# Attention and two expert layers: the order of turned blocks in slot 1, and of one key split

## What was changed

In slot 1 of a pair that has blocks for the third bank, the turning phase now begins with the tile's first block, low and high half, and takes the third bank's low halves behind it; the other slots keep their order. In slot 1 the semaphore `low_thirds` is raised twice: behind the tile's first block (its high half), and by the last low half of the third bank. ScalarE's second exponential of the slot waits for the first of the two; TensorE's own high halves of the third bank wait for the second. In the other slots `low_thirds` is now raised by the last low half of the third bank in place of the tile's first low half. And GpSimd splits the second pair's key tails ahead of the first pair's second batch of scalings, in place of behind it; for all other pairs the order stays.

```diff
--- before.py
+++ after.py
@@ -232,7 +232,7 @@
         for at in range(pairs + 2):
             for s in range(slots):
                 if has_third(at, s) and turned_index(at, s) is not None:
-                    low_third_phases += 1
+                    low_third_phases += 2 if s == 1 else 1
                     low_third_count[at, s] = low_third_phases
                 for kind, there in (("kq", has_kq(at, s)), ("rest", has_rest(at, s)), ("x", has_rest_product(at, s))):
                     if there:
@@ -443,8 +443,10 @@
                 normalise(g, 0)
                 if g + 1 < pairs:
                     split_keys(g + 1, 0, KA, 0, main)
+                if g == 0:
+                    split_keys(g + 1, 0, TAILS, main, half)
                 normalise(g, 1)
-                if g + 1 < pairs:
+                if 0 < g < pairs - 1:
                     split_keys(g + 1, 0, TAILS, main, half)
                 normalise(g, 2)
                 if g + 1 < pairs:
@@ -526,7 +528,7 @@
 
                 return nc.tensor.transpose(out, source[rows(u), :], ident[rows(u), rows(u)])
 
-            def turn_phase(i, thirds, third_done, low_third_phase):
+            def turn_phase(i, thirds, third_done, low_third_phase, tile_first):
 
                 pair, j = i // key_tiles, i % key_tiles
                 if j == 0:
@@ -545,16 +547,24 @@
 
                 count = len(thirds)
                 for n in range(len(tiles) + count):
-                    if n < count:
-                        third_half(n, 0)
+                    if tile_first:
+                        third = n - 1 if 1 <= n <= count else None
+                        tile = 0 if n == 0 else n - count
                     else:
-                        if n == count and i > 0:
+                        third = n if n < count else None
+                        tile = n - count
+                    if third is not None:
+                        low_third = third_half(third, 0)
+                        if third == count - 1:
+                            low_third.then_inc(low_thirds, 1)
+                    else:
+                        if tile == 0 and i > 0:
                             pe.wait_ge(t_out[0], i)
-                        low_half = tile_half(n - count, 0)
-                        if n == count and thirds:
-                            low_half.then_inc(low_thirds, 1)
+                        low_half = tile_half(tile, 0)
                     if n < len(tiles):
                         high_half = tile_half(n, 1)
+                        if n == 0 and tile_first:
+                            high_half.then_inc(low_thirds, 1)
                         if n == len(tiles) - 1:
                             high_half.then_inc(t_done[1], 1)
                     else:
@@ -684,7 +694,7 @@
                         multiply_rest(at - 1, at, s)
                     thirds, third_done = third_blocks(at, s, at)
                     if i is not None:
-                        turn_phase(i, thirds, third_done, low_third_count.get((at, s)))
+                        turn_phase(i, thirds, third_done, low_third_count.get((at, s)), s == 1 and bool(thirds))
                     elif thirds:
                         turn_blocks(third_ps, thirds, third_done)
                     if at == 0:
@@ -955,7 +965,7 @@
                     if at < pairs:
                         exponentials(at, s, 0)
                         if s == 1 and at >= 2:
-                            act.wait_ge(low_thirds, low_third_count[at, s])
+                            act.wait_ge(low_thirds, low_third_count[at, s] - 1)
                         exponentials(at, s, 1)
                     if at == 0 and s == 1:
                         act.wait_ge(first_turned, 5)
```

## What the kernel has to compute

```python
# q, k, v: (4, 8, 1152, 64) float32, 32 heads in all
q_pool = q.reshape(B, H, S // 2, 2, D).mean(axis=3)      # 576 queries for each head
scores = scale * q_pool @ k.transpose(0, 1, 3, 2)        # 576 x 1152
scores = scores - max(scores, axis=-1)
attn = exp(scores)
attn = attn / (sum(attn, axis=-1) + 1e-9)
x = attn @ v
# then _moe_ref (SoLU layer, 2304 tokens) and _moe2_ref (8 experts, top 1)
```

## The kernel as it stood

| | us |
|---|---|
| median of 3 runs | 1006.14 (1005.59 to 1006.89) |
| the profiled execution, its own time | 1004.82 |
| its span in the trace | 1002.8 |
| TensorE busy | 981.1 (98%) |
| VectorE busy | 702.4 (70%) |
| ScalarE busy | 611.1 (61%) |
| GpSimd busy | 448.9 (45%) |

### Profiler output for the unedited kernel

The page is one execution under the profiler, slowest core; times in us unless marked ns, Lnnn a source line. Parts: engine busy times, 40 slices in busy tenths (PEclk is TensorE's granted clock), DMA queues, the critical chain, the costliest instruction groups (busy, mean ns, idle before and its releaser), DMA issues.

```text
span 1002.8 us, 24575 instructions
## 1 busy us (share of the span) xinstructions
PE 981.1 (98%) x8598; PEld 715.2 (71%) x8598; DVE 702.4 (70%) x1543; ACT 611.1 (61%) x1358; POOL 448.9 (45%) x525
## 2 busy tenths in 40 slices
PE   8899999999999999999999999989999999999997
PEld 5566666666666666557788888877888888888885
DVE  5888888888888889854799998989756324133111
ACT  5788888888888888755733443463855444244221
POOL 4877877777888777632222221161212111111101
PEclk9999999999999999999999999989999999999999
DMA  5544444444444445125000000145766615111100
GB/s 142 132 106 110 110 111 110 108 111 111 114 113 102 108 115 151 26 85 179 22 22 22 22 22 22 63 169 188 260 236 205 222 43 194 51 43 34 44 22 2
DMA packets 102321, 101.59 MB, mean 101 GB/s; under 512 B 50926, under 2 KB 71406, under 8 KB 102064
## 3 DMA queue, kind: packets, MB, share of 16 engines
q1 hardware_dynamic: 96976, 88.07, 30.0%
q0 software_dynamic: 4000, 11.28, 3.5%
q10 hardware_dynamic: 1216, 0.59, 0.2%
HBM read 74.73 MB, written 11.27 MB: 86 GB/s over the span
## 4 chain that ended last, share of the span: by engine, by line
PE 49%; ACT 1%; DVE 1%; issue 0%; DMA 0%; POOL 0%; POOLq 0%; DVEq 0%; ACTq 0%
PE wide_ps L988 10%; PE wide_ps L990 10%; PE wide_ps L989 10%; PE o_ps L990 5%; PE o_ps L988 5%; PE o_ps L989 5%; PE t_ps L1469 2%; PE t_ps L1352 1%; PE wide_ps L1427 1%; DMA x_in<-token_rows,source_rows 0%; PE wide_ps L1487 0%; ACT junk_sq L1884 0%; ACT w_split L1943 0%; DVE x_lo L1743 0%; POOL x_lo L1267 0%
## 5 line engine op out<-in xcount | busy, mean ns | idle before, releaser
L424 POOL TENSOR_SCALAR probs<-probs,shares,recips 128x576 f32<-128x576 f32 x286 | 232.4, 829 | 65.5 <-DVE recips L727 65.5
L886 ACT ACTIVATE probs<-wide_ps,lows 128x576 f32<-128x576 f32 x288 | 211.0, 737 | 57.2 <-DVE lows L701 53.8
L701 DVE TENSOR_REDUCE lows<-wide_ps 128x1 f32<-128x576 f32 x288 | 204.6, 750 | 8.5 <-PE wide_ps L580 4.2
L626 PE MATMUL pv_ps<-pt,values 128*64 128x512 f32 x576 | 155.4, 618 | 0.5 <-DVE pt L734 0.3
L1286 POOL DMA_INDIRECT out<-junk,target_rows x25 | 29.5, 1179 | 253.8 <-ACT junk L2014 253.5
L734 DVE COPY pt<-t_ps 128x512 f32<-128x512 f32 x144 | 99.2, 689 | 45.7 <-PE t_ps L527 42.7
L527 PE MATMUL t_ps<-ident,probs 64*128 64x64 f32 x2304 | 123.8, 227 | 0.2 <-DVE pt L734 0.2
L527 PEld LDWEIGHTS t_ps<-ident,probs 64*128 64x128 f32 x2304 | 104.1, 139 | 22.5 <-issue 17.9
L1837 DVE TENSOR_TENSOR y_lo<-t_ps,y_hi 128x512 fp32r<-128x512 f32 x50 | 32.2, 684 | 92.4 <-ACT y_hi L2007 92.4
L1572 DVE SCALAR_TENSOR_TENSOR junk<-x_rows,emb 128x512 f32<-128x512 f32 x128 | 94.5, 791 | 0.1
L881 ACT COPY pt<-t_ps 128x512 f32<-128x512 f32 x144 | 84.7, 588 | 15.9 <-PE t_ps L527 15.8
(11 more groups left out here) (303 smaller groups left out, 2303.7 us busy)
## 6 DMA issues: line engine op xcount, KB each, us to landing
w_raw_e<-in_moe_w SPq DMA_DIRECT2D x60, 512.0 KB, 5.4
k_raw<-in_k SPq DMA_DIRECT2D x32, 256.0 KB, 2.9
q_raw<-in_q SPq DMA_DIRECT2D x30, 256.0 KB, 4.2
qt_hi<-qx_hi SPq DMA_DIRECT2D x60, 128.0 KB, 2.9
qt_lo<-qx_lo SPq DMA_DIRECT2D x60, 128.0 KB, 2.7
token_rows<-x_rows SPq DMA_DIRECT2D x18, 256.0 KB, 2.0
values<-in_v SPq DMA_DIRECT2D x32, 128.0 KB, 2.7
values<-in_v SPq DMA_DIRECT2D x64, 64.0 KB, 2.7
```

The costliest lines, as they stand in the source:

```text
L424: nc.gpsimd.tensor_scalar(where, where, raises[:, par, s, c:c + 1], recips[:, par, s:s + 1], ALU.mult, ALU.mult).then_inc(norm_done if c e ...
L626: last = nc.tensor.matmul(pv_ps[rows(h), :], values[pair % 2][:, h, j, :], pt[i % 2][:, :, h * main // 2:(h + 1) * main // 2], start=(j == 0),
L701: nc.vector.tensor_reduce(lows[:, g % 2, s, c:c + 1], s_ps[c][:, :, 0:part], AX.XY, ALU.max, negate=True).then_inc(low_done[c], 1)
L886: nc.scalar.activation(two_halves(probs(g, s)[:])[:, :, columns(c)], s_ps[c][:, :, 0:part], ACT.Exp, bias=lows[:, g % 2, s, c:c + 1], scal ...
```

## A guess before measuring

TensorE was taken as the attention stage's limit. Gains of 2.8 us and 1.0 us made 3.8 us, less 0.5 us for refilled gaps: 1006.1 - 3.3 = 1002.8 us, between 1001.2 and 1005.0 us.

## Measured

Faster: a run takes 0.62% less time than it did.

The changed kernel takes 999.79 us (median of 6, 998.83 to 1000.38), the kernel before in the same rounds 1005.8 us (1005.05 to 1006.89). The ratio is 0.9938 with an interval of 0.9926 to 0.9951: 6.0 us less, where 3.3 us had been forecast. The profiled execution took 999.27 us, against 1004.82 us before.

A forecast was written before the change was run, and what follows sets the result against it.

The forecast's parts named there:

- two stops: Attention stage, TensorE: the late scores in slot 1 of 14 pairs, 2.8 us, and the second pair's split wait, 1.0 us.
- The stop in slot 1: Slot 1 of 14 pairs: ScalarE's second exponential follows its predecessor at once, 0.17 to 0.25 us a pair, 2.8 us.
- the phase of turns keeps its length: Slot 1's turning phase: turning the tile's first block first leaves the phase as long as before; no time counted.
- The head of the second pair: TensorE's 1.38 us stop for the tails' split goes, 0.3 to 0.4 us returns as a new wait; 1.0 us left.
- Taking 0.5 us off for the stages behind: Expert stages, a TensorE chain, pass on most of the 3.8 us; 0.5 us is lost to gaps that refill.
- no instruction is added: Slot 1's new order of turns and shorter wait were said to add no instruction; no time counted.
- The way to a slower kernel: Slot 1: ScalarE's copy of the tile before comes 0.25 us late in most pairs, adding 3.5 us: 1008.6 us; slower 0.03.

## Looking back

### Why the prediction was right about its two stops and wrong in its sum

The forecast was 3.3 us less, the measured change 6.0 us. The main cause, the largest of several, is the shorter hold of ScalarE in slot 1, the second of the nine score tiles of a pair of heads, where its second exponential now waits for fewer of TensorE's turns (transposes). With everything of the change but that early wait the kernel took 1001.97 us, with it 999.79 us: 2.2 us, or 2.5 us if each is taken against the kernel before of its own rounds (1005.5 and 1005.8 us). In the traces it is 2.33 us over 13 pairs, 0.18 us a pair, which is what the profile before showed as the exponential's wait (2.5 us over 14).

**The stop in slot 1.** I had forecast that the exponential would follow its predecessor at once, at 0.17 to 0.25 us a pair, 2.8 us in all. It did, and the idle time of ScalarE (0.18 us), not the longer one of TensorE's weight load (0.25 us), is its worth. In sum the pairs gained 0.25 us each, 3.24 us, because of a term that the sum didn't have. (At 0.18 us in 14 pairs the forecast term of 2.8 us measures 2.5 us.)

**The missing term: the semaphore's raise in the other slots.** This step failed: I had written that the phase of turns keeps its length, and put nothing down for it. But TensorE waits on its own semaphore before it turns the third bank's high halves, and in slots 0, 2, 3, 5, 6 and 8 the change lets the third bank's last low half raise it, one turn earlier. With that moved alone the last scores came 0.89 us earlier, 0.07 us a pair; the kernel took 1005.03 us against 1005.89 us (ratio 0.9983 to 1.0001). The diff shows it; it was read as bookkeeping.

**The head of the second pair.** Forecast: TensorE's 1.38 us stop for the key tails goes and 0.3 to 0.4 us come back where the first tile is turned, 1.0 us net. The trace shows a new stop of 0.37 us there and 1.20 us net; with GpSimd's new order alone it was 1.13 us, and the kernel took 1004.44 us against 1005.5 us. The term was right to 0.2 us, and its working less so: GpSimd idled 0.27 us for the tails, not 0.15 us, and its last scalings ended at 26.89 + 9.64 = 36.53 us, not 36.16 us; TensorE came later too.

**What the sum left out at that stop: the clock.** In three of the five traces of kernels that still have the 1.38 us stop, the granted clock falls from 1.00 to 0.50 of full speed behind it, at 33.2 to 34.9 us, for 3.4 to 6.8 us; in the three traces without the stop it stays at 1.00 there. So do the executions: with the tails split early the mean granted clock was 0.993 or more in all 21 executions of three kernels; of the kernel before, 9 of 20 and 10 of 21 had 0.992 or less, and took 1.0 to 1.1 us longer (1006.06 against 1005.11 us, 1006.51 against 1005.37 us). With GpSimd's order moved alone the time fell by 0.7 us against the executions at the higher clock and by 1.1 us against all. The trace of the kernel before is one without the fall, which fits that the traces differ by 5.5 us where the medians differ by 6.0 us. How the fall comes to cost 1 us is open: in the traces it took 0.4 to 0.5 us from the lead in the second pair where it lasted 6.8 us and nothing where it lasted 3.4 us, and two of the three have a longer stretch at 0.50 near 670 us as well (10.2 us in place of 6.8 us).

**Taking 0.5 us off for the stages behind, and "no instruction is added".** Both steps failed, the first in its sign. The attention passed on 4.14 of its 4.44 us, and then 1.20 us more were gained at the load of the expert embeddings, on which ScalarE waits and TensorE behind it. The 15 instructions that the new order adds on TensorE moved a 16384-byte instruction packet from 2.9 us behind the load's issue to 5.9 us ahead of it, and the load landed in 7.3 us in place of 8.5 us. With nothing but 15 satisfied waits added to the old kernel, the load landed in 7.4 us, TensorE's matmul behind it came 1.08 us sooner after the issue, and the median was 1.0 us lower (interval of the ratio 0.9984 to 1.0002, so by times alone not clear of zero). In that kernel's own trace the gain was lost again near 675 to 690 us (span 1002.9 against 1002.8 us), where more of its matmuls fell in the 6.8 us at 0.50 of full speed; that this is the reason is not tested; in the changed kernel it lasted to the end. That the load's neighbours slow it was my first explanation; with them moved behind its landing it still took 8.1 us. No run shows what the packet carries. What the runs show is its place: the 15 waits were added on TensorE alone, and with them it started 5.9 us ahead of the load's issue in place of 2.9 us behind.

**The sum.** In the profiled executions: 2.33 us from the early wait, 0.91 us from the earlier raise, 1.20 us from the second pair's head and 1.20 us from the moved packet are 5.6 us, against a span that is 5.5 us shorter; the 6.0 us of the medians has the clock's share besides. Smaller shifts remain and cancel nearly: 0.2 us at the start and 0.3 us at the end of the attention lost, 0.4 us gained near 680 to 740 us. They were not tested one by one; 0.2 us of the loss in the last pair shows in the two kernels whose attention was not shortened too, so it belongs to that one execution of the kernel before.

**The way to a slower kernel** that I had named, the first turn held up by ScalarE's copy, didn't come: in the slot shown the copy ended at 84.61 + 0.59 = 85.20 us and the phase began at 85.96 us.

### What to carry to other kernels

Read each moved semaphore raise as a change of its own, also where an engine waits on what it has just issued itself: here one turn earlier was worth 0.07 us a pair. Where a stage behind the change waits for one large load right after its issue, look for instruction packets in the DMA view of that stretch; here 15 instructions more ahead of it won 1.1 us behind the load that had nothing to do with the change's aim, and adding as many satisfied waits to the old kernel told the two apart. Before two traces are compared, compare the stretches at the lower clock: here one stop of 1.38 us was followed by such a stretch in some executions and not in others, and the times of the kernel fell in two groups 1.0 to 1.1 us apart. And where the feeding engine's short wait and the bottleneck's longer stop behind it are both noted (0.18 and 0.25 us here), count the short one.

### What the runs showed of the hardware that was not expected

With one instruction packet of 16384 bytes in its stretch the 2 MB load landed in 8.1 to 8.5 us, without it in 7.1 to 7.4 us: 0.7 to 1.4 us of delay, about what the packet itself took in the trace (0.96 to 1.02 us in the four kernels that have it there). Separating that load from 4096 packets of 4 bytes, which had been issued right behind it, changed its landing only from 8.5 to 8.1 us.

A stop of TensorE of 1.37 to 1.40 us, followed by shorter ones of 0.5 to 0.9 us, was followed by 3.4 to 6.8 us at 0.50 of full speed in three traces of five; the other two, with the same stop, stayed at 1.00.
